# One MoE kernel: experts' tiles of 128 and 256 tokens in place of 256 alone, a table made on GpSimd, and routing buffers elsewhere in SBUF

## What was changed

The expert's tokens are put in tiles of two kinds: as many of 256 as their number asks for, and where the last ones fit in 128, one of 128 for them. The small tiles run first, for all experts, and at least one of them runs in any case; then the tiles of 256. In the space of places a small tile still takes 256, with the second block empty. TensorE, ScalarE and VectorE have a loop for each kind. The table of which expert a tile belongs to is worked out on GpSimd, in a sequence of dependent steps on one partition; its length is still worked out on VectorE. The base of the big tiles enters the ranks by one more matmul. SPARE, the number of tiles beside which other work is placed, goes from 5 to 3, and the dense stage's rows are loaded four at a time in place of two. The routing constants move behind the buffers of the dense stage in SBUF.

```diff
+
 MINT = 8
...
-        ones = sb("ones", [P, P], BF16)
-        iota = sb("iota", [P, P], BF16)
-        iota_b = sb("iota_b", [P, NBLK, NTT], BF16)
-        rev = sb("rev", [P, E1])
-        firsts = sb("firsts", [P, TILES])
-        before = sb("before", [P, E, E])
-        tile_no = sb("tile_no", [P, NTT], BF16)
-        lane_no = sb("lane_no", [P, 1])
         g_in = sb("g_in", [P, TB])
...
-        token = sb("token", [P, LT], I32)
-        token_f = sb("token_f", [P, LT])
...
+            iota = sb("iota", [P, P], BF16)
+            iota_b = sb("iota_b", [P, NBLK, NTT], BF16)
+            rev = sb("rev", [P, E1])
+            firsts = sb("firsts", [P, TILES])
+            before = sb("before", [P, E1, E])
+            tile_no = sb("tile_no", [P, NTT], BF16)
+            lane_no = sb("lane_no", [P, 1])
+            token = sb("token", [P, LT], I32)
+            token_f = sb("token_f", [P, LT])
+            avg = sb("avg", [P, P], BF16)
+            steps = sb("steps", [P, 2 * (NT // TOK)])
             lmax = sb("lmax", [P, NTT])
             ldiff = sb("ldiff", [P, NTT, E])
...
+            pool.memset(x_out[:, 1, :], 0.0).then_inc(s_clr, 1)
...
-            pool.wait_ge(s_table, 1)
+            done = [0]
+
+            def step(ins):
+                done[0] += 1
+                ins.then_inc(s_tbl, 1)
+                pool.wait_ge(s_tbl, done[0])
+
+            pool.wait_ge(s_base, 1)
+            step(pool.tensor_tensor(since[:, :, :], firsts[0:1, :].unsqueeze(2).to_broadcast([1, TILES, 2 * E]),
+                                    ebase[0:1, 1:E1, :].rearrange("p e k -> p (e k)").unsqueeze(1)
+                                    .to_broadcast([1, TILES, 2 * E]), ALU.subtract))
+            step(pool.tensor_scalar(ended[:, :, :], since[:, :, :], 0.0, None, ALU.is_ge))
+            for n in (8, 4, 2, 1):
+                step(pool.tensor_tensor(ended[:, :, 0:n], ended[:, :, 0:n], ended[:, :, n:2 * n], ALU.add))
+
+            step(pool.tensor_scalar(past[:, :], firsts[0:1, :], small_end[0:1, 0:1], -float(E), ALU.is_ge, ALU.mult))
+            step(pool.tensor_tensor(texp[:, :], ended[:, :, 0], past[:, :], ALU.add))
+            step(pool.tensor_scalar(table[0:1, 0:TILES], texp[:, :], float(E - 1), None, ALU.min))
+            pool.sem_inc(s_table, 1)
+
+            pool.wait_ge(s_table, 2)
...
             take_rows(0)
             next_rows(0)
             next_gates(0)
             pool.wait_ge(s_place, 1)
-            list_tokens(0, 5)
+            list_tokens(0, 4)
             put_rows(0, True)
-            list_tokens(5, 8)
             take_rows(1)
             rows_there(0)
             next_rows(1)
             next_gates(1)
-            list_tokens(8, 12)
+            list_tokens(4, 5)
             put_rows(1, True)
-            list_tokens(12, LT)
-            with pool.Fori(2, rest) as i:
+            take_rows(2)
+            rows_there(1)
+            next_rows(2)
+            next_gates(2)
+            list_tokens(5, 10)
+            put_rows(2, True)
+            take_rows(3)
+            rows_there(2)
+            next_rows(3)
+            next_gates(3)
+            list_tokens(10, LT)
+            put_rows(3, True)
+            with pool.Fori(4, rest) as i:
...
-                load_rows(0, 2 * j, 2 * j + 2)
+                load_rows(0, 4 * j, 4 * j + 4)
                 next_gates(i)
-                pool.wait_ge(s_fin, 32 * j + 32)
+                pool.wait_ge(s_fin, 64 * j + 64)
                 put_rows(i, True)
...
                 for t in range(2):
-                    act.activation(x_hi[:, t * (KD // 2):(t + 1) * (KD // 2), :], ps_x[t][:, :, :], ACT.Copy)\
-                        .then_inc(s_xhi, 1)
+                    act.activation(x_hi[:, t * (KD // 2):(t + 1) * (KD // 2), 0:tokens], ps_x[t][:, :, 0:tokens],
...
+
+            def hidden_high(i, f, tokens):
...
-            step(dve.tensor_tensor(above[:, :, :], total[:, 0:E].unsqueeze(2).to_broadcast([P, E, NT // TOK]),
-                                   firsts[:, 0:NT // TOK].unsqueeze(1).to_broadcast([P, E, NT // TOK]), ALU.is_gt))
+            step(dve.tensor_tensor(above[:, :, :], total[:, 0:E].unsqueeze(2).to_broadcast([P, E, 2 * (NT // TOK)]),
+                                   steps[:, :].unsqueeze(1).to_broadcast([P, E, 2 * (NT // TOK)]), ALU.is_gt))
+
+            step(dve.tensor_reduce(etiles[:, :, :], above[:, :, :].rearrange("p e (j k) -> p e k j", k=2), AX.X, ALU.add))
+            step(dve.tensor_tensor(etiles[:, :, 0], etiles[:, :, 0], etiles[:, :, 1], ALU.subtract))
+            step(dve.tensor_tensor(earlier[:, :, :, :], before[:, :, :].unsqueeze(2).to_broadcast([P, E1, 2, E]),
+                                   etiles[:, :, :].rearrange("p e k -> p k e").unsqueeze(1).to_broadcast([P, E1, 2, E]),
+                                   ALU.mult))
+            step(dve.tensor_reduce(ebase[:, :, :], earlier[:, :, :, :], AX.X, ALU.add))
+            step(dve.tensor_scalar(small_end[:, :], ebase[:, E, 0:1], float(TOK), None, ALU.max))
+
+            dve.tensor_scalar(big_base_b[:, :], ebase[:, :, 1], small_end[:, 0:1], None, ALU.add).then_inc(s_bigb, 1)
-            step(dve.tensor_reduce(etiles[:, :], above[:, :, :], AX.X, ALU.add))
-            step(dve.tensor_tensor(earlier[:, :, :], before[:, :, :],
-                                   etiles[:, :].unsqueeze(1).to_broadcast([P, E, E]), ALU.mult))
-            step(dve.tensor_reduce(ebase[:, :], earlier[:, :, :], AX.X, ALU.add))
-            step(dve.scalar_tensor_tensor(out=ends[:, :], in0=etiles[:, :], scalar=float(TOK), in1=ebase[:, :],
-                                          op0=ALU.mult, op1=ALU.add))
+            step(dve.tensor_scalar(ebase[:, :, 1], ebase[:, :, 1], small_end[:, 0:1], None, ALU.add))
+            dve.sem_inc(s_base, 1)
+            step(dve.tensor_tensor(shift[:, :], ebase[:, 0:E, 0], ebase[:, 1:E1, 1], ALU.subtract), wait=False)
+            step(dve.scalar_tensor_tensor(out=tcount[:, :], in0=ebase[0:1, E, 1:2], scalar=1.0 / TOK, in1=spare[:, :],
-
-            step(dve.tensor_tensor(ended[:, :, :], ends[0:1, 0:E - 1].unsqueeze(1).to_broadcast([1, TILES, E - 1]),
-                                   firsts[0:1, :].unsqueeze(2).to_broadcast([1, TILES, E - 1]), ALU.is_le))
-            step(dve.tensor_scalar(table[0:1, TILES:TILES + 1], tcount[:, :], float(MINT), -float(SPARE), ALU.max, ALU.add),
-                 wait=False)
-            step(dve.tensor_reduce(texp[:, :], ended[:, :, :], AX.X, ALU.add))
-            step(dve.tensor_copy(table[0:1, 0:TILES], texp[:, :]))
+            step(dve.tensor_scalar(tleast[:, :], small_end[0:1, :], 1.0 / TOK, 2.0, ALU.mult, ALU.add), wait=False)
+            step(dve.tensor_scalar(table[0:1, TILES + 1:TILES + 2], small_end[0:1, :], 1.0 / TOK, None, ALU.mult))
+            step(dve.tensor_tensor(tmost[:, :], tcount[:, :], tleast[:, :], ALU.max))
+            step(dve.tensor_scalar(table[0:1, TILES:TILES + 1], tmost[:, :], float(MINT), -float(SPARE), ALU.max, ALU.add))
             dve.sem_inc(s_table, 1)
 
-            step(dve.tensor_tensor(slot[:, :, :], ranks[:, :, 0:E],
-                                   per_expert(ebase[:, :]), ALU.add))
+
+            step(dve.tensor_tensor(rest_of[:, :, :], ranks[:, :, 0:E], per_expert(ebase[:, 1:E1, 1]), ALU.is_gt))
+            step(dve.tensor_tensor(moved_by[:, :, :], rest_of[:, :, :], per_expert(shift[:, :]), ALU.mult))
+            step(dve.tensor_tensor(slot[:, :, :], ranks[:, :, 0:E], moved_by[:, :, :], ALU.add))
...
+            dve.wait_ge(s_table, 2)
             rest = dve.value_load(table[0:1, TILES:TILES + 1], min_val=MINT - SPARE, max_val=TILES - SPARE)
+            small = dve.value_load(table[0:1, TILES + 1:TILES + 2], min_val=1, max_val=E)
...
-            def split_x(n):
-                    dve.tensor_tensor(x_lo[:, k, :], ps_x[t][:, :, :], x_hi[:, k, :].bitcast(F32), ALU.subtract)\
-                        .then_inc(s_xlo, 1)
+                    dve.tensor_tensor(x_lo[:, k, 0:tokens], ps_x[t][:, :, 0:tokens], x_hi[:, k, 0:tokens].bitcast(F32),
+                                      ALU.subtract).then_inc(s_xlo, 1)
...
-                    if t == 0:
+                for t in range(tokens // P):
+                    if t == 0 and tokens > P:
                         dve.wait_ge(s_y, i + 1)
                     else:
                         dve.wait_ge(s_used, i * FB + FB + RING)
                     dve.scalar_tensor_tensor(out=x_out[:, t, :], in0=ps_y[t][:, :],
                                              scalar=g_nat[:, t:t + 1],
-                                             in1=x_nat[:, t, :], op0=ALU.mult, op1=ALU.add).then_inc(s_xo, 1)
-
-            with dve.Fori(0, rest + SPARE - 1) as i:
+                                             in1=x_nat[:, t, :], op0=ALU.mult, op1=ALU.add).then_inc(s_xo, TOK // tokens)
+
+            def tile_pass(i, tokens):
                 for f in range(FB):
...
-                sums_out(i)
```

(122 more changed lines are left out.)

19 lines of the change are left out of this document (9 added, 10 removed).

## The computation

```python
# x: 3072 tokens of 512, the output of a chunked attention (4 batches x 768 tokens)
def _moe_ref(x, w_skip, w_gate, w1, w2):          # 8 experts, w1[e] 512x1024, w2[e] 1024x512
    do_compute = x @ w_skip > 0                   # the other tokens skip the experts
    out = x.copy()
    xc = x[do_compute]
    logits = xc @ w_gate
    e_idx = np.argmax(logits, axis=1)             # one expert for each token
    gate_w = softmax(logits)[np.arange(len(xc)), e_idx]
    for e in range(8):
        mask = e_idx == e
        y[mask] = gate_w[mask, None] * (np.maximum(xc[mask] @ w1[e], 0.0) @ w2[e])
    out[do_compute] = xc + y
    return out

def _moe2_ref(x, w1, w2, w3, w_out):              # all tokens, d_ff 768
    h = np.maximum(np.maximum(x @ w1, x @ w2), x @ w3)
    return h @ w_out
```

## Baseline

| | us |
|---|---|
| median of 3 runs | 684.65 (684.02 to 686.56) |
| the profiled execution: its own time | 685.26 |
| the profiled execution: span | 683.5 |
| TensorE (PE) busy | 655.5 (96%) |
| VectorE (DVE) busy | 466.3 (68%) |
| ScalarE (ACT) busy | 321.1 (47%) |
| GpSimd (POOL) busy | 178.8 (26%) |
| chain that ended last: PE share | 92% |

### Profiler output for the unedited kernel

How to read it: one execution, slowest core, us unless ns; L and a number is a source line. 1 busy time by engine, 2 the same in 40 slices (tenths; PEclk the granted TensorE clock), 3 DMA queues, 4 the chain that set the end, 5 groups by cost and what they waited for, 6 DMA issues and landing times.

```text
span 683.5 us, 13090 instructions
## 1 busy us (share of the span) xinstructions
PE 655.5 (96%) x4868; PEld 550.0 (80%) x4868; DVE 466.3 (68%) x818; ACT 321.1 (47%) x502; POOL 178.8 (26%) x199
## 2 busy tenths in 40 slices
PE   5999965899999999999999999999999999999998
PEld 3778853798999999988788888888888888888886
DVE  5778858676666566699798894267888616887510
ACT  4444431555555555555554554245365523545311
POOL 7321221657766665523500003100000220000000
PEclk9999995999999999999999999999999999999999
DMA  8999965767666766620711115111111110110011
GB/s 309 416 343 335 344 230 179 237 180 235 211 203 219 263 225 213 211 95 8 277 62 62 36 57 185 62 61 56 38 62 62 47 78 31 63 62 31 1 62 62
DMA packets 32504, 101.05 MB, mean 148 GB/s; under 512 B 6012, under 2 KB 6156, under 8 KB 32336
## 3 DMA queue, kind: packets, MB, share of 16 engines
q1 hardware_dynamic: 26288, 87.12, 36.8%
q0 software_dynamic: 6176, 13.41, 5.5%
HBM read 87.11 MB, written 16.80 MB: 152 GB/s over the span
## 4 chain that ended last, share of the span: by engine, by line
PE 92%; DVE 4%; DMA 1%; issue 1%; ACT 1%; SPq 1%; POOL 0%; DVEq 0%; POOLq 0%
PE ps_c L1505 9%; PE ps_c L1506 8%; PE ps_c L1507 8%; PE ps_b L1507 5%; PE ps_b L1505 5%; PE ps_b L1506 5%; PE ps_y L1505 4%; PE ps_h L1505 4%; PE ps_h L1507 4%; PE ps_h L1506 4%; PE ps_y L1506 4%; PE ps_y L1507 4%; PE ps_s L1400 4%; PE ps_o L1415 4%; PE ps_f L1507 2%; PE ps_f L1506 2%
## 5 line engine op out<-in xcount | busy, mean ns | idle before, releaser
L1148 DVE TENSOR_TENSOR w_lo<-raw,w_hi 128x1024 fp32r<-128x1024 f32 x64 | 79.7, 1256 | 45.9 <-ACT w_hi L767 45.8
L767 ACT ACTIVATE w_hi<-raw 128x1024 fp32r<-128x1024 f32 x64 | 67.8, 1059 | 59.7 <-PE ps_y L1507 48.6
L1171 DVE TENSOR_TENSOR u_lo<-u_f,u_hi 128x1792 fp32r<-128x1792 f32 x27 | 55.5, 2055 | 50.2 <-ACT u_hi L757 50.2
L1505 PE MATMUL ps_c<-c_hi,u_lo 128*128 128x512 f32 x216 | 85.3, 395 | 0.6
L1506 PE MATMUL ps_c<-c_lo,u_hi 128*128 128x512 f32 x216 | 84.2, 390 | 0.0
L1507 PE MATMUL ps_c<-c_hi,u_hi 128*128 128x512 f32 x216 | 84.1, 389 | 0.0
L1505 PE MATMUL ps_h<-x_hi,w_lo 128*128 128x256 f32 x256 | 72.3, 282 | 0.6 <-DVE x_lo L1155 0.6
L1507 PE MATMUL ps_h<-x_hi,w_hi 128*128 128x256 f32 x256 | 72.4, 283 | 0.0
L712 POOL DMA_INDIRECT out<-f_out,order x16 | 17.8, 1115 | 208.5 <-ACT f_out L727 207.9
L1506 PE MATMUL ps_h<-x_lo,w_hi 128*128 128x256 f32 x256 | 72.4, 283 | 0.0
L727 ACT ACTIVATE f_u<-ps_c 128x512 f32<-128x512 f32 x58 | 34.7, 598 | 69.7 <-PE ps_c L1507 67.4
(11 more groups left out here) (217 smaller groups left out, 1510.7 us busy)
## 6 DMA issues: line engine op xcount, KB each, us to landing
raw<-wpack SPq DMA_DIRECT2D x64, 512.0 KB, 4.3
u_f<-wunit SPq DMA_DIRECT2D x27, 512.0 KB, 3.3
v_sb<-vW SPq DMA_DIRECT2D x32, 390.0 KB, 5.6
k_sb<-kT SPq DMA_DIRECT2D x32, 250.0 KB, 5.0
q_sb<-qT SPq DMA_DIRECT2D x16, 384.0 KB, 6.1
x_dram<-x_buf SPq DMA_DIRECT2D x4, 1536.0 KB, 11.0
f_in<-x_dram SPq DMA_DIRECT2D x1, 2048.0 KB, 9.2
out<-f_out SPq DMA_DIRECT2D x8, 256.0 KB, 2.0
```

The costliest lines, as they stand in the source:

```text
L767: act.activation(w_hi[c % RING][:, :], raw[:, c % RAW, :], ACT.Copy).then_inc(s_whi, 1)
L1148: dve.tensor_tensor(w_lo[c % RING][:, :], raw[:, c % RAW, :], w_hi[c % RING][:, :].bitcast(F32), ALU.subtract).then_inc(s_wlo, 1)
L1171: dve.tensor_tensor(u_lo[n % UBUF][:, 1:8, :], u_f[n % UBUF][:, 1:8, :], u_hi[n % 2][:, :, :].bitcast(F32), ALU.subtract).then_inc(s_ulo, 1)
L1505: pe.matmul(out_, a_lo, b_hi, start=first, stop=False, skip_group_check=goes_on)
```

## A guess before measuring

TensorE was taken to set the pace in the loop over tiles, GpSimd's chain coming to the front in small ones. 684.65 - 15 (small tiles) + 2.5 (bookkeeping) = 672 us; likeliest 673, range 665 to 699.

## On the chip

About level: a run takes 0.43% less time than it did.

| | before | after |
|---|---|---|
| median of all 20 executions each, us | 686.08 (684.02 to 687.31) | 688.50 (678.81 to 698.67) |
| undisturbed executions, after to before | | 0.9957, interval 0.9939 to 0.9974 |
| profiled execution, us (its span) | 685.26 (683.5) | 678.81 (677.0) |
| TensorE (PE) busy, us | 655.5 | 643.9 |
| PE's share of the chain that ended last | 92% | 85% |

Ten of the changed kernel's 20 executions took 691 to 699 us at a mean granted clock (TensorE's) of 0.96 in place of 0.98, the ratio leaves them out, and none of the 99 executions of the kernel before in this and the later series is over 691 us. So the long executions come with the change and belong to its price. By the ratio the change gains 0.4%, about 3 us; by the medians of all executions it loses 2.4 us; the profiled execution is the shortest of the 20. The forecast was 673 us.

The account below looks back on a forecast made before the run.

Parts of the forecast that it names:

- bookkeeping: Routing: some 1.3 us more on VectorE, and about ten dependent GpSimd table steps delaying the first weights; 2.5 us lost in all.
- TensorE's clock: Loop over experts' tiles: TensorE busy for all 23.44 us of a tile with full clock; the sum had no clock term.
- The number of small tiles: Loop over experts' tiles: three small tiles estimated, perhaps two, from rows read off DMA rates; together 15 us saved.
- the price of a chunk: Small tile's products: TensorE alone would want about 1.5 us a chunk, VectorE about 1.7.
- GpSimd's chain: Scatter to landed gather, 16 us, plus 3 to 4 for turning and splitting: tiles 1 and 2 about 19.5 us, saving 4 each.
- The strongest way to the other side: Small tiles' fp32r products: if 128 columns cost as much as 512, a tile takes about 28 us, kernel about 700; slower 0.26.

## Looking back

### Why the prediction missed the size, and in half of the executions the direction

The forecast was 12 us less, as 15 us saved in three small tiles and 2.5 us lost to bookkeeping. Undisturbed executions show 3 less, in a second series none (ratio 1.0002), and the medians of all executions lie 2.4 and 7.7 us above those of the kernel before (688.50 against 686.08, and 693.46 against 685.77). In the shortest execution, where nothing disturbs the small tiles, the two of them save 9.3 us, 1.3 go for the later start and 1.5 in the dense stage, most of it in a new wait; 6.5 us stay.

**The main cause of the measured time: TensorE's clock, which the sum put at nothing.** The forecast went by rows in which the granted clock was 1.00 throughout. With the small tiles' first product widened to 256 columns and the rest of the change as it was, the kernel took 681.61 us, with none of 12 executions over 688; as made it took 688.50 and 693.46 us in two series, with 17 of 32 over 690. Before, TensorE had one gap of 0.3 us in the tiles. Small tiles open gaps of 0.6 to 3.2 us, for the rows and for their split. In one execution of 693.27 us the clock fell to 0.50 in such a gap and stayed there through tile 1, 31.6 us; in one of 683.14 us, of a version with 12 more dummy products in routing, it fell for 6 us and tile 1 took 24.3 us. Gaps are not the whole of it. With the first product in matmuls of 64 columns the clock fell after 3.3 us at full level although TensorE had worked without a gap for over 50 us. With 128 columns, dummies in the gaps left four of 12 executions over 690 us, and shorter DMAs without and with dummies two of 16. With 256 columns, alone or with these remedies, it was none of 34, and the medians are 681 to 682 us, though one of those traces has gaps of 1.8 and 1.7 us at 1.00. By those numbers two small tiles are worth 8 us against the same kernel without them (689.65 to 681.61), some 3 us go for bookkeeping, and the change as made loses the rest and more to gaps and clock.

**The number of small tiles, the largest wrong term of the sum itself: 4 us that were never there.** Three were estimated, from 206 rows in tile 1 and 320 in tiles 1 and 3 together; there are two. The bytes of GpSimd's queue give 176 rows for tile 1 and 137 for tile 3: the sum of 313 was read nearly rightly, and its split was not. The 197 GB/s of tile 1's window less the weights' 179 leaves 18, and such a remainder also holds whatever else moved in it; 114 rows lay too near to the limit of 128 to be counted.

**A small tile's first product costs nearly as much as a big one's.** The step that failed is the price of a chunk, "about 1.5 us" on TensorE. The fp32r matmuls of the first product start each 0.111 us with 128 columns and each 0.120 us with 256; with 64 they still start each 0.11 us. A chunk is 12 x 0.111 + 3 x 0.232, about 2.04 us, in place of 2.82: only the second product, where the 128 tokens are weights and not columns, became cheaper. So tile 0 saved 5.7 us, not 7. Each of these matmuls loads 128 columns of new weights, and that load is the likeliest floor; no run keeps the weights to show it. The sum halved the columns and took these loads, which overlap the matmuls before, as free; they are free only as long as the columns take longer. The Trainium skill (TensorE: Matmul & The Clock Gate, section LDWEIGHTS (loading the stationary operand)) has a weight load at columns / 1.2 ns, by which 128 columns are an estimated 107 ns; this case's 0.11 us agrees.

**GpSimd's chain.** Storing a tile's results, then fetching the rows of the next but one, was forecast to set the pace in tile 1 and give it 19.5 us; it took 20.1, with TensorE waiting 1.9 us for the rows. This step held. Cutting the empty block's DMAs to 16 partitions gave 18.7 us.

**The bookkeeping** was put at 2.5 us. With both small tiles worked on as 256 the kernel took 689.65 us, 3.2 more than before by the ratio of 1.0047. The index comes 2.7 us later (116.65, before 113.94), not 1.3: 1.2 us of it is VectorE slowed while GpSimd works on the table (shift 0.79 us beside it, 0.17 without; moved_by 0.74 and 0.36). The Trainium skill (GPSIMD Engine Reference, section 8. Key points) says that GpSimd shares its SBUF interfaces with VectorE and contends with instructions of two SBUF inputs; the trace agrees in the main: rest_of, which has one input in PSUM, took 0.37 us between the two, but slot_m, with two inputs in SBUF, kept its 0.36 us beside the shortest of GpSimd's additions.

**The strongest way to the other side**, 28 us a small tile, did not come by the way named (128 columns as dear as 512, which start each 0.23 us). But a small tile of 31.6 us was seen, by the clock. That 688.50 us lies inside the stated range of 665 to 699 is luck: the range's upper part stood for another mechanism.

What stays open: what holds ScalarE for 1.9 and 2.75 us before it splits tile 1's rows in two of the traces with 128 columns (0.43 us in the shortest execution), which opens TensorE's gap of 1.9 us there; what then decides in which execution the clock falls, since such gaps stand in traces with and without a fall; why wider matmuls keep it up; and what the moved buffers and SPARE cost alone, which was run only together with the rest.

### What to carry to other kernels

Price a narrower matmul by the start-to-start step of its neighbours, and ask which of the two halves is the weight: halving the columns of an fp32r matmul with fresh weights saved 7% of its time, halving the number of weight tiles saved half. Where a stage on TensorE is made shorter, look at once at what it used to cover, because the new gaps can cost more than their own length by the clock: one of 4.4 us, with 1.8 us of work in it, was followed by 31.6 us at the lower level. If columns are free, keep them full, and judge by many executions: the single profiled one here was 4 us better than the typical undisturbed one.

### What the runs showed of the hardware that was not expected

- An fp32r matmul with new 128x128 weights starts each 0.11 us at the full clock with 64 or 128 columns, 0.120 with 256, and each 0.21 us at the lower level with 64 or 128.
- In matmuls of 64 columns the granted clock fell from 1.00 to 0.50 (1.2 GHz) at 179.1 us, with TensorE busy without a gap since 125.3 us, and had stayed at 0.50 for 48 us of unbroken work before. With 128 columns it stayed low for most of a tile (0.53 on average over 31.6 and 32.7 us) and was at 1.00 for the whole of the next stage, once with another tile of 128 columns in it.
- ScalarE stood idle for 1.9 and 2.75 us, with its input ready and nothing named as the releaser, at the end of tile 0 in two traces.
- An 8-element subtraction on VectorE took 0.79 us beside GpSimd's arithmetic and 0.17 us without it.
